# Long convolution with a rational MLP: in the last stage GpSimd's slope runs one pair ahead, and the two halves of the x*y split stand elsewhere in their steps

### Which function is being tuned?

```python
# x, v: (2, 12480, 128); pos_emb: (12480, 64); w_in: (128, 2048); w_out: (2048, 128); all float32
h_filt = (np.maximum(pos_emb @ w1, 0.0) @ w2) * np.exp(-0.01 * pos)[:, None]
u = x * v
y = irfft(rfft(u, n=2*S, axis=1) * rfft(h_filt, n=2*S, axis=0)[None], n=2*S, axis=1)[:, :S]
x = (x * y).reshape(B * S, D)

h = x @ w_in
P = a[0] + a[1]*h + a[2]*h**2 + a[3]*h**3
Q = 1.0 + abs(b[0])*abs(h) + abs(b[1])*h**2
out = (P / (Q + 1e-06)) @ w_out
```

### What does the change do?

In the last stage:

- UNFOLD, TIMES_X, TURN_IN, SPLIT_HI and SPLIT_LO keep the step of the first half of the block; the second half moves one step later: (2, 5) becomes (2, 6), (4, 7) becomes (4, 8), (5, 8) becomes (5, 9). SUMS stays (0, 8).
- GpSimd makes slope q+1 in front of den q; slope 0 stands ahead of the loop. The same instructions run, in another order.
- ScalarE's xy_hi copy stands behind mag and square of its step; before it stood in front of them.
- VectorE's xy_lo subtraction stands behind the numerator of its step; before it stood in front of it.

```diff
--- before.py
+++ after.py
@@ -586,7 +586,7 @@
 
 
 
-            UNFOLD, TIMES_X, TURN_IN, SPLIT_HI, SPLIT_LO = (2, 5), (4, 7), (4, 7), (5, 8), (5, 8)
+            UNFOLD, TIMES_X, TURN_IN, SPLIT_HI, SPLIT_LO = (2, 6), (4, 8), (4, 8), (5, 9), (5, 9)
             SUMS, TURN_OUT, LEAVE = (0, 8), (0, 12), (2, 14)
 
             @block.sync
@@ -635,13 +635,18 @@
                     nc.gpsimd.tensor_tensor(den[:, q % DEEP], slope[:, q % DEEP], mag[:, q % DEEP], ALU.mult).then_inc(den_done, 1)
 
                 pool.wait_ge(coef_ready, 1)
+                slopes(0, 0)
                 for q in range(PER):
-                    slopes(0, q)
+                    slopes((q + 1) // PER, (q + 1) % PER)
                     dens(0, q)
-                with pool.Fori(1, ITERS) as i:
+                with pool.Fori(1, ITERS - 1) as i:
                     for q in range(PER):
-                        slopes(i, q)
+                        slopes(i + (q + 1) // PER, (q + 1) % PER)
                         dens(i, q)
+                for q in range(PER):
+                    if q + 1 < PER:
+                        slopes(ITERS - 1, q + 1)
+                    dens(ITERS - 1, q)
 
             @block.scalar
             def _(act):
@@ -710,11 +715,11 @@
                                 act.wait_ge(stored[s], before * 16)
                             nc.scalar.activation(o_s[:, s], m_p[0:ROWS].rearrange("p (j d) -> p j d", j=JB),
                                                  ACT.Copy).then_inc(o_done, 1)
+                    if ahead:
+                        from_h(i + (q + LEAD_E) // PER, (q + LEAD_E) % PER)
                     if more and m in SPLIT_HI:
                         half = SPLIT_HI.index(m)
                         split_hi((blk + 1) * 2 + half, (q // BLOCK_PAIRS + 1) % SLOTS, half)
-                    if ahead:
-                        from_h(i + (q + LEAD_E) // PER, (q + LEAD_E) % PER)
 
                 for q in range(PER):
                     step(0, q, True, True)
@@ -821,10 +826,10 @@
                             sums(c)
                     if more and m in TIMES_X:
                         times_x(nxt + TIMES_X.index(m), i + (q // BLOCK_PAIRS + 1) // SLOTS, s, TIMES_X.index(m))
+                    if ahead:
+                        numerator(i + (q + LEAD_E) // PER, (q + LEAD_E) % PER)
                     if more and m in SPLIT_LO:
                         split_lo(nxt + SPLIT_LO.index(m), s, SPLIT_LO.index(m))
-                    if ahead:
-                        numerator(i + (q + LEAD_E) // PER, (q + LEAD_E) % PER)
 
                 for q in range(PER):
                     step(0, q, True, True)
```

### What did one profiled run look like?

How to read it: one execution, slowest core, us unless ns; L and a number is a source line. 1 busy time by engine, 2 the same in 40 slices (tenths; PEclk the granted TensorE clock), 3 DMA queues, 4 the chain that set the end, 5 groups by cost and what they waited for, 6 DMA issues and landing times. The chain is left out here.

```text
span 2172.2 us, 33906 instructions
## 1 busy us (share of the span) xinstructions
PE 2009.2 (92%) x8964; PEld 1463.6 (67%) x8964; DVE 1832.5 (84%) x2511; ACT 1824.1 (84%) x2671; POOL 1892.2 (87%) x1218
## 2 busy tenths in 40 slices
PE   7999499999959999999999999999999999999997
PEld 4777499999936666666666666666666666666664
DVE  4888488888849898989898988989888988898987
ACT  4888466666649998999999989999998989998998
POOL 3777398888839999999999999999999999999997
PEclk9999799999969999999999999999999999999999
DMA  6999766677531111111111111111111111111100
GB/s 178 312 305 309 191 162 172 178 181 180 128 86 31 31 31 31 30 31 30 31 30 31 34 31 31 30 33 50 36 31 31 30 31 30 31 30 31 30 13 12
DMA packets 65791, 175.60 MB, mean 81 GB/s; under 512 B 5046, under 2 KB 8414, under 8 KB 62686
## 3 DMA queue, kind: packets, MB, share of 16 engines
q1 hardware_dynamic: 65694, 174.67, 29.5%
HBM read 102.89 MB, written 71.76 MB: 80 GB/s over the span
## 5 line engine op out<-in xcount | busy, mean ns | idle before, releaser
L635 POOL TENSOR_TENSOR den<-slope,mag 128x832 f32<-128x832 f32 x480 | 948.1, 1975 | 43.4 <-POOL slope L627 4.6
L879 PE MATMUL acc_p<-g_s,w_out_k 128*128 128x416 f32 x1920 | 775.8, 527 | 61.3 <-DVE oT L801 38.5
L760 DVE SCALAR_TENSOR_TENSOR num<-square,level,h_p 128x832 f32<-128x832 f32 x480 | 517.7, 1078 | 116.2 <-ACT square L668 82.6
L627 POOL TENSOR_SCALAR slope<-mag,den_c 128x832 f32<-128x832 f32 x480 | 500.3, 1042 | 79.6 <-ACT mag L660 46.3
L879 PEld LDWEIGHTS acc_p<-g_s,w_out_k 128*128 128x128 f32 x1920 | 343.4, 190 | 315.5 <-issue 184.6
L793 DVE SCALAR_TENSOR_TENSOR g_s<-num,ratio,r_p 128x832 f32<-128x832 f32 x480 | 517.6, 1078 | 41.0 <-ACT r_p L684 26.8
L668 ACT ACTIVATE square<-h_p,centre 128x832 f32<-128x832 f32 x480 | 477.9, 996 | 7.7 <-DVE mag L755 5.3
L868 PE MATMUL h_p<-xy_hi,w_lo 128*128 128x416 f32 x960 | 448.5, 467 | 32.1 <-DVE num L760 29.5
L677 ACT ACTIVATE den<-den 128x832 f32<-128x832 f32 x480 | 450.1, 938 | 21.2 <-POOL den L635 21.1
L684 ACT ACTIVATE r_p<-den 128x832 f32<-128x832 f32 x480 | 436.2, 909 | 0.7 <-DVE g_s L793 0.7
L868 PE MATMUL h_p<-xy_lo,w_hi 128*128 128x416 f32 x960 | 338.0, 352 | 0.0
(11 more groups left out here) (79 smaller groups left out, 2807.9 us busy)
## 6 DMA issues: line engine op xcount, KB each, us to landing
bent<-bent_s SPq DMA_DIRECT2D x60, 576.0 KB, 6.2
bin_s<-bent SPq DMA_DIRECT2D x24, 1440.0 KB, 9.7
x_s<-in_x SPq DMA_DIRECT2D x60, 416.0 KB
back<-back_s SPq DMA_DIRECT2D x24, 960.0 KB, 7.8
vin_s<-back SPq DMA_DIRECT2D x30, 768.0 KB, 5.9
v_s<-in_v SPq DMA_DIRECT2D x30, 416.0 KB
out<-o_s SPq DMA_DIRECT2D x60, 208.0 KB
pos_s<-in_pos_emb SPq DMA_DIRECT2D x30, 88.0 KB
```

The source lines that it names most:

```text
L627: nc.gpsimd.tensor_scalar(slope[:, q % DEEP], mag[:, q % DEEP], den_c[:, 1:2], den_c[:, 0:1], ALU.mult, ALU.add).then_inc(slope_done, 1)
L635: nc.gpsimd.tensor_tensor(den[:, q % DEEP], slope[:, q % DEEP], mag[:, q % DEEP], ALU.mult).then_inc(den_done, 1)
L760: nc.vector.scalar_tensor_tensor(out=num[:, q % NUMS], in0=square[:, q % SQUARES], scalar=level[:], in1=h_p[:, q % 2, :, 0:TOK], op0=ALU.a ...
L879: mm = nc.tensor.matmul(acc_p[:, 0:TOK], w_out_k[:, ft], g_s[:, q % DEEP, t], start=(ft == 0), stop=(ft == FT - 1))
```

### How fast was the old version?

| | |
|---|---|
| median of 3 runs | 2175.2 us |
| profiled execution, its own time | 2174.0 us |
| span of the profiled execution | 2172.2 us |
| TensorE busy | 2009.2 us, 92% |
| VectorE (DVE) busy | 1832.5 us, 84% |
| ScalarE (ACT) busy | 1824.1 us, 84% |
| GpSimd (POOL) busy | 1892.2 us, 87% |

### What was predicted before the run?

The prediction took GpSimd to bound the last stage: 97 us of its idle time removed, 49 us taken back by slope being wanted earlier, 5 us less for TensorE's own waits, giving 2132 us, range 2098 to 2174.

### Faster or slower?

New time over old: 0.9773, so faster.

The changed kernel takes 2125.16 us (median of 4 runs, 2124.51 to 2127.52) against 2175.05 us for the kernel before in the same runs: ratio 0.9773, 95% interval 0.9761 to 0.9784. Its profiled execution has a span of 2122.7 us (before 2172.2).

The account below looks back on a forecast made before the run.

Parts of the forecast that it names:

- GpSimd bounds the last stage: Last stage: each of 480 steps needs 3017 ns of GpSimd, while one step lasts 3.20 us.
- Another instruction between slope q and den q takes away the idle time in front of den: GpSimd, last stage: most of the 28.4 us idle in front of den per 1000 us, 0.09 us a step, should go.
- The copies behind mag and square take away the wait for the transposes and with it most of slope's 34.7 us: ScalarE's xy_hi: transposes are done by then, so most of GpSimd's 34.7 us idle before slope per 1000 us should go.
- The lost lead takes back half, 49 us: GpSimd wants slope q+1 one den (about 2 us) earlier; renewed waits for ScalarE's mag cost 49 of 97 us.
- the gross gain: GpSimd, last stage: both idle parts gone, 63.1 us in 312 steps, would save 97 us in 480.
- the loss: Last stage: what is taken off the 97 us, 49 us for slope wanted earlier and 5 us for TensorE's own waits.
- The strongest way to the other side, that the lost lead eats the gain, 2199 us: GpSimd, last stage: losing 0.25 us every step, against 0.20 us removed, adds 24 us, to 2199 us; chance of slower 0.13.
- TensorE's own waits cost 5 us: TensorE, last stage: its own waits make the gain 5 us less.

### Why the time fell by 50 us, and what the prediction had right and wrong

The main cause: in the kernel before, ScalarE stood idle for TensorE's transposes in front of its xy_hi copy, twice a block, 57.9 us in 1000 us of the last stage, and everything behind that copy in its program came late: mag, square, and through them VectorE's numerator and GpSimd's slope. The transposes were late because they stand behind other matmuls in TensorE's program: in one case their input was ready at 1532.55 us and they started at 1534.45. The change lets the copy come when its input is ready. Everything in the change but GpSimd's new order took the kernel to 2129.83 us from 2175; GpSimd's new order alone took it to 2180.77, slightly slower; the changed kernel with both copies put back into their old places took 2181.4 us. With the copies in their old places but a step later, so that their inputs were long ready, it took 2125.6 us, the time of the change. That a wait is removed, and not that a copy is moved, makes the gain. In the steady part of the stage the step fell from 3.201 to 3.092 us, 34 of every 1000 us and not all 57.9; with GpSimd's old order it stopped there because GpSimd's own pair takes 3.09 us.

The forecast was 2132 us (2098 to 2174) with 0.78 for faster, and 2125.16 us was measured. Its mechanism for the copies was right; some of its steps were not.

- "GpSimd bounds the last stage": this was the step that failed. Between 1000 and 2000 us GpSimd was busier than ScalarE and VectorE (936.45 us against 921.83 and 885.86), but when its new order alone shortened its pair of slope and den by 0.14 us, the step stayed at 3.201 us. ScalarE set the pace. In these 1000 us of the kernel before, each of its logarithms started at least 1.50 us after the den that it reads was done, so it never waited for GpSimd, while GpSimd's slope waited 34.7 us for ScalarE's mag. The rule that the busiest engine is the one to optimize first is in the Trainium skill, Perfetto Trace Analysis, section Identifying the Most-Contended Engine. Here the measurement decides against it: what paid was to remove the waits of an engine with a lower share. GpSimd became the limit only once the waits were gone: with its old order and the copies moved, it was busy for 970.58 us of 1000, and its other 29.4 us stood in front of den, which waits there for the slope just made.
- "Another instruction between slope q and den q takes away the idle time in front of den": it did, 28.4 us to 0.0 in 1000 us. The term was sized too small: 0.09 us a step from the idle column, while the pair without waits went from 3.09 to 2.95 us, 0.14 a step. Instructions that don't wait for their predecessor overlap it a little, and the idle column can't show an overlap that isn't there yet. Records that overlap a little are also why the forecast's parts of a step, 3.017 us of work and 0.20 us of idle time, come to more than the 3.205 us that a step lasted. The order paid little all the same: on top of the moved copies it took the time from 2129.83 to 2125.16 us, with overlapping intervals, and nothing in the steady part, where 320 steps took 989.6 us with either order.
- "The copies behind mag and square take away the wait for the transposes and with it most of slope's 34.7 us": the first half holds, 57.9 us to 0.0. The second half holds with GpSimd's old order, where slope's idle time went to 0.0: slope had waited 46.3 us for ScalarE's mag over the whole stage, and everything but the order gained 44.9 us (2174.68 to 2129.83). The forecast had scaled this term to 53 us. In the changed kernel slope's idle time rose from 35.1 to 42.3 us in 1000, as slope is wanted one den earlier.
- "The lost lead takes back half, 49 us": the direction was right, the size too small. Without any wait, 479 steps at 2.95 us instead of 3.189 would give 114 us, and 53 came, so 61 us were taken back or never to be had. The half was a guess. The error in the gross gain (97 us forecast) and that in the loss (54) went opposite ways and nearly cancelled, so that the forecast came within 7 us is in part luck. The split between the two terms was wrong: nearly all of the gain came from the copies, and the order's term was lost nearly whole.
- "The strongest way to the other side, that the lost lead eats the gain, 2199 us": it shows with GpSimd's order alone changed, which took 2180.77 us. It was 6 us slower, not 24: the idle time in front of slope rose by 40.5 us in 1000, about what 312 pairs shorter by 0.14 us save (44 us), and the profiled step stayed at 3.201 us. Where the 6 us come from is open.
- "TensorE's own waits cost 5 us": not seen. Before, its h matmuls stood idle 17.8 us in 1000 us, nearly all for the numerator, after 1.0; its wait for oT stayed (28.4 and 28.9).

Not foreseen at all was that xy_lo matters. With xy_hi moved and xy_lo left in front of the numerator, the kernel took 2156.65 us. The numerator then stands behind xy_lo, which waits for xy_hi, which now comes after square. No run moved xy_lo alone. The two halves of the change on ScalarE and VectorE belong together. What was not needed is the later step for the second half of the block: with it put back the kernel took 2124.55 us.

What keeps the steady part of the changed kernel at 3.092 us a step rather than 2.95 was not isolated. ScalarE is busy 957.33 us of 1000 and idle 42.6 us; GpSimd is busy 957.73 us and idle 42.3 us, all in front of slope. ScalarE's 27.5 us in front of square are not the limit: with the second half of the block back in its old steps they were 9.6 us and the time was the same. Its other 15.1 us stand at the first instruction of its loop body, 1.5 us once in 32 steps, though the den that it reads was done at least 1.8 us earlier; the mag behind it is then late, and slope waits 12.9 us in 1000 for these mags alone. The kernel before has the same idle time (15.2 us). No run removed it. That ScalarE and GpSimd hold each other up through mag for the rest is argued from these numbers, not shown.

### What carries over to other kernels?

On an in-order engine ask of each instruction that waits what stands behind it and doesn't need to: a side job of 0.5 us whose input was 1.4 us late cost about 50 us here with the second copy that depends on it, and either place where its input is ready (the end of the step, or a step later) was as good. The engine that is busiest need not be the one that sets the pace. Work and idle time add up to the whole on every engine, so look at who waits for whom: here ScalarE never waited for GpSimd, GpSimd waited for ScalarE, and shortening GpSimd brought nothing. Pair a wait with the instruction that it names before believing it, as that one may have ended long before. When a producer's copy is moved back, move its consumer on the other engine too, or the wait only changes engines.

### What did the runs show of the hardware?

GpSimd's start-to-start time depends on whether an instruction waits for the one just before it: between 1000 and 2000 us den starts 1.11 to 1.22 us (median 1.13) after a slope of 1.04 us in the kernel before, where it reads that slope, and 0.99 to 1.02 us (median 1.00) after one in the changed kernel, where it doesn't. So a dependent neighbour costs about 0.13 us here. The Trainium skill, GPSIMD Engine Reference, section 2.1 Instruction dispatch, says that completion gates whatever waits on the semaphore but does "not hold back the next Pool instruction"; the trace of the changed kernel agrees, with den starting at 1516.38 us, 0.03 us before the profile ends the slope in front of it.

ScalarE's records overlap too: in the changed kernel r_p starts 0.79 us after a logarithm of 0.91 us (1500.81 after 1500.02). So the sum of its mean durations overstates its work.
